# Final combine as fp32 products of 32 rows, and other places for two soft weight matrices

### Which function is being tuned?

```python
logits = x @ phi                       # 3072 x 32
d = softmax of logits over the tokens  # exp, sum + 1e-09
slot_input = (d.T @ x).reshape(E, S_per_e, D)
for e in range(E):
    h = np.maximum(slot_input[e] @ w1[e], 0.0)
    slot_out[e] = h @ w2[e]            # w1[e], w2[e]: 1.57 MB each
c = softmax of logits over the slots   # exp, sum + 1e-09
return c @ slot_out                    # 3072 x 32 times 32 x 384
```

### Which lines change?

The combine weights are transposed as they are, four tiles at once: 6 transposes of fp32 where there were 24, with two ScalarE copies behind them where there were six, and without the copies that made the parts. The slot output is replicated to four groups of 32 rows in two half-width products, and ScalarE and VectorE copy one half each. The final product of tile t is an fp32 product of 32 rows, at row group t % 4, so that four neighbouring tiles use four different row groups. The output is stored as one tile, eleven pairs, one tile. There are 14 places for soft matrices: matrices 8 and 9 are loaded before the last routed product ends, 13 gets a place of its own, and 14 and 15 reuse the first two.

```diff
+    STORES = ((0, 1), *((t, t + 2) for t in range(1, NT - 1, 2)), (NT - 1, NT))
...
-            parts_s = overlay(late, "parts_s", [P, DM], f32r)
+            s_rep = overlay(late, "s_rep", [P, DM])
...
-        c_quad = bT_area[:, 0:8 * P].rearrange("p (i t q s) -> p i t q s", i=2, t=4, q=4)
+        cT = bT_area[:, 0:G4 * P].rearrange("p (g t) -> p g t", t=P)
...
-        soft += [parts_home[:, MAT:2 * MAT], high_home[:, 0:MAT], high_home[:, MAT:2 * MAT], hid_home[:, 0:MAT],
-                 rows_home[:, 0:MAT], rows_home[:, MAT:2 * MAT]]
+        soft += [parts_home[:, MAT:2 * MAT], parts_home[:, 0:MAT], rows_home[:, 0:MAT], high_home[:, 0:MAT],
+                 high_home[:, MAT:2 * MAT], hid_home[:, 0:MAT], rows_home[:, MAT:2 * MAT]]
...
             sp.wait_ge(h_mm, 4 * E)
             load_soft(sp, 7)
+            load_soft(sp, 8)
+
+            sp.wait_ge(SA_mm, 1)
+            load_soft(sp, 9)
             sp.wait_ge(f2_mm, 2 * E)
-            load_soft(sp, 8)
-            load_soft(sp, 9)
             load_soft(sp, 10)
-
-            sp.wait_ge(S_mm, 1)
             load_soft(sp, 11)
             load_soft(sp, 12)
 
+            sp.wait_ge(S_mm, 1)
+            load_soft(sp, 13)
+
             sp.wait_ge(H_mm, 1)
-            load_soft(sp, 13)
+            load_soft(sp, 14)
             sp.wait_ge(O_mm, 1)
-            load_soft(sp, 14)
-            sp.wait_ge(H_mm, 2)
             load_soft(sp, 15)
 
-            for t in range(0, NT, 2):
-                sp.wait_ge(fin_act, t // 2 + 1)
-                sp.wait_ge(fin_dve, t // 2 + 1)
-                sp.dma_start(out_tiles[:, t:t + 2, :], outs[:, t:t + 2, :]).then_inc(out_st, 16)
+            for lo, hi in STORES:
+                sp.wait_ge(fin_act, (hi + 1) // 2)
+                if hi // 2:
+                    sp.wait_ge(fin_dve, hi // 2)
+                sp.dma_start(out_tiles[:, lo:hi, :], outs[:, lo:hi, :]).then_inc(out_st, 16)
...
-            nc.scalar.activation(parts_s[:, :], bank[6][:, 0:DM], ACT.Copy).then_inc(s_hi, 1)
+            nc.scalar.activation(s_rep[:, 0:DM // 2], bank[6][:, 0:DM // 2], ACT.Copy).then_inc(s_ready, 1)
...
-            dve.wait_ge(s_hi, 1)
-            for j in (1, 3):
-                rows = slice(NSL * j, NSL * (j + 1))
-                V.tensor_tensor(parts_s[rows, :], bank[6][rows, 0:DM], parts_s[rows, :].bitcast(fp32), ALU.subtract).then_inc(s_lo, 1)
+            dve.wait_ge(orep_mm, 2)
+            V.tensor_copy(s_rep[:, DM // 2:DM], bank[5][:, 0:DM // 2]).then_inc(s_ready, 1)
...
-            def quad_T(g):
-                pe.wait_ge(c_lo, g + 1)
-                if g >= 2:
-
-                    pe.wait_ge(cT_ready, g - 1)
-                for i in range(4):
-                    last = T.transpose(bank[g % 2][:, i * P:(i + 1) * P],
-                                       c_quad[:, g % 2, i, :, :].rearrange("p q s -> p (q s)"), ident[:, :])
-                last.then_inc(cT_mm, 1)
+            def weights_T():
+                pe.wait_ge(c_ready, 1)
+                for g in range(G4):
+                    last = T.transpose(bank[g // 4][:, g % 4 * P:(g % 4 + 1) * P],
+                                       cc[:, 4 * g:4 * g + 4, :].rearrange("p t s -> p (t s)"), ident[:, :])
+                    if g in (3, G4 - 1):
+                        last.then_inc(cT_mm, 1)
...
-                if e >= 3:
-                    quad_T(e - 3)
+                if e == 4:
+                    weights_T()
                 if e >= 1:
                     down(e - 1)
-            quad_T(G4 - 1)
             down(E - 1)
 
             pe.wait_ge(osb_ready, 1)
-            T.matmul(bank[6][:, 0:DM], fold[:, :], osb, start=True, stop=True).then_inc(orep_mm, 1)
-            pe.wait_ge(cT_ready, G4)
-            pe.wait_ge(s_lo, 2)
+            for i in range(2):
+                T.matmul(bank[6 - i][:, 0:DM // 2], fold[:, :], osb[:, i * DM // 2:(i + 1) * DM // 2],
+                         start=True, stop=True).then_inc(orep_mm, 1)
+            pe.wait_ge(cT_ready, 2)
+            pe.wait_ge(s_ready, 2)
             for t in range(NT):
                 if t >= 8:
                     pe.wait_ge((fin_act, fin_dve)[t % 2], t // 2 - 3)
-                T.matmul(bank[t % 8][:, 0:DM], parts_c[:, t, :], parts_s[:, :], start=True, stop=True).then_inc(fin_mm, 1)
+                rows = slice(NSL * (t % 4), NSL * (t % 4 + 1))
+                T.matmul(bank[t % 8][:, 0:DM], cT[rows, t // 4, :], s_rep[rows, :], start=True, stop=True,
+                         tile_position=(NSL * (t % 4), 0)).then_inc(fin_mm, 1)
```

More of the change, by code:

```diff
@@ L230, in bass_linear_attention__top1_moe__soft_moe_kernel @@
         osb = carve_low(1, DM)[:, 0, :]
-        parts_c = w1p[0][:, :, :].rearrange("p k f -> p (k f)").rearrange("p (t q) -> p t q", q=P)
         outs = home[:, 0:NT * DM].rearrange("p (t n) -> p t n", n=DM)
@@ L360, in bass_linear_attention__top1_moe__soft_moe_kernel @@
         cT_ready = sem("cT_ready")
-        c_hi = sem("c_hi")
-        c_lo = sem("c_lo")
         rc_ready = sem("rc_ready")
@@ L375, in bass_linear_attention__top1_moe__soft_moe_kernel @@
         orep_mm = sem("orep_mm")
-        s_hi = sem("s_hi")
-        s_lo = sem("s_lo")
+        s_ready = sem("s_ready")
         fin_mm = sem("fin_mm")
@@ L547, in _ @@
             load_soft(sp, 7)
+            load_soft(sp, 8)
+            sp.wait_ge(SA_mm, 1)
+            load_soft(sp, 9)
             sp.wait_ge(f2_mm, 2 * E)
-            load_soft(sp, 8)
-            load_soft(sp, 9)
             load_soft(sp, 10)
-            sp.wait_ge(S_mm, 1)
             load_soft(sp, 11)
             load_soft(sp, 12)
+            sp.wait_ge(S_mm, 1)
+            load_soft(sp, 13)
             sp.wait_ge(H_mm, 1)
-            load_soft(sp, 13)
+            load_soft(sp, 14)
             sp.wait_ge(O_mm, 1)
-            load_soft(sp, 14)
-            sp.wait_ge(H_mm, 2)
             load_soft(sp, 15)
-            for t in range(0, NT, 2):
-                sp.wait_ge(fin_act, t // 2 + 1)
-                sp.wait_ge(fin_dve, t // 2 + 1)
-                sp.dma_start(out_tiles[:, t:t + 2, :], outs[:, t:t + 2, :]).then_inc(out_st, 16)
-            sp.wait_ge(out_st, 16 * (NT // 2))
+            for lo, hi in STORES:
[3 more added lines that the diff above has]
+                sp.dma_start(out_tiles[:, lo:hi, :], outs[:, lo:hi, :]).then_inc(out_st, 16)
+            sp.wait_ge(out_st, 16 * len(STORES))
         @block.gpsimd
@@ L857, in _ @@
             act.dma_start(cc, l_tiles).then_inc(lt_in, 16)
[L859 to L867, removed]
             for e in range(E):
@@ L877, in _ @@
                     nc.scalar.activation(cc, cc, ACT.Exp).then_inc(c_ready, 1)
-                    act.wait_ge(c_ready, 1)
-                    for g in range(2):
-                        quad_high(g)
-                if e >= 3:
[L882 to L885, removed]
+                if e == 4:
+                    for i, (lo, hi) in enumerate(((0, 4), (4, G4))):
+                        act.wait_ge(cT_mm, i + 1)
+                        nc.scalar.activation(cT[:, lo:hi, :], bank[i][:, 0:(hi - lo) * P].rearrange("p (g t) -> p g t", t=P),
+                                             ACT.Copy).then_inc(cT_ready, 1)
             act.wait_ge(orep_mm, 1)
-            nc.scalar.activation(parts_s[:, :], bank[6][:, 0:DM], ACT.Copy).then_inc(s_hi, 1)
+            nc.scalar.activation(s_rep[:, 0:DM // 2], bank[6][:, 0:DM // 2], ACT.Copy).then_inc(s_ready, 1)
             act.wait_ge(rc_ready, 1)
@@ L1235, in _ @@
             V.tensor_copy(slT[:, :, :], bank[1][:, 0:KD * NSL].rearrange("p (k s) -> p k s", s=NSL)).then_inc(slT_ready, 1)
[L1237 to L1242, removed]
             for e in range(E):
```

### What did one profiled run look like?

How to read it: one execution, slowest core, us unless ns; L and a number is a source line. 1 busy time by engine, 2 the same in 40 slices (tenths; PEclk the granted TensorE clock), 3 DMA queues, 4 the chain that set the end, 5 groups by cost and what they waited for, 6 DMA issues and landing times.

```text
span 383.7 us, 9416 instructions
## 1 busy us (share of the span) xinstructions
PE 352.5 (92%) x3869; PEld 307.7 (80%) x3869; DVE 233.1 (61%) x524; ACT 160.9 (42%) x328; POOL 116.1 (30%) x139
## 2 busy tenths in 40 slices
PE   5899999999999998589999999999999998999860
PEld 5788888888888887449999999999999986444450
DVE  6666668577867779466474757575767543152170
ACT  1245345435534663125545454544465411123260
POOL 2786456648837943610010101010101011000000
PEclk9999999999999999789999999999999999599986
DMA  7799999989645600159988685454554474999258
GB/s 127 168 223 267 246 243 239 214 205 216 127 83 128 137 24 32 58 154 323 396 332 323 206 307 168 165 169 164 168 166 167 166 285 135 400 390 388 95 180 313
DMA packets 109243, 79.59 MB, mean 207 GB/s; under 512 B 78494, under 2 KB 102319, under 8 KB 109200
## 3 DMA queue, kind: packets, MB, share of 16 engines
q1 hardware_dynamic: 103344, 72.62, 63.1%
q10 hardware_dynamic: 3808, 3.67, 3.0%
q0 software_dynamic: 2048, 2.70, 2.0%
HBM read 68.15 MB, written 13.51 MB: 213 GB/s over the span
## 4 chain that ended last, share of the span: by engine, by line
PE 82%; DVE 7%; DMA 5%; issue 2%; ACT 1%; DVEq 0%; POOL 0%; SPq 0%; POOLq 0%; ACTq 0%
PE bank L1545 17%; PE bank L1582 17%; PE bank L1373 7%; PE bank L1398 5%; PE bank L1404 5%; DMA home<-in_moe_w_dram 4%; PE bank L1309 3%; PE bank L1393 3%; PE bank L1300 3%; PE bank L1319 3%; PE bank L1341 2%; PE bank L1500 2%; PE bank L1330 2%; PE bank L1624 2%; DVE home L1277 2%
## 5 line engine op out<-in xcount | busy, mean ns | idle before, releaser
L656 POOL DMA_INDIRECT slot_logits<-Lg,idu x16 | 15.3, 954 | 146.3 <-DVE Lg L1154 143.9
L1545 PE MATMUL bank<-xgTp_low,w1p_high 128*128 128x224 f32 x192 | 53.3, 278 | 1.6 <-DVE xgTp_low L1133 1.6
L1582 PE MATMUL bank<-hTp_high,w2p_low 128*128 128x224 f32 x192 | 53.3, 278 | 0.0
L1582 PE MATMUL bank<-hTp_low,w2p_high 128*128 128x224 f32 x192 | 52.7, 275 | 0.0
L1545 PE MATMUL bank<-xgTp_high,w1p_low 128*128 128x224 f32 x192 | 52.7, 274 | 0.0
L1545 PE MATMUL bank<-xgTp_high,w1p_high 128*128 128x224 f32 x192 | 52.6, 274 | 0.0
L1582 PE MATMUL bank<-hTp_high,w2p_high 128*128 128x224 f32 x192 | 52.5, 274 | 0.0
L1133 DVE TENSOR_TENSOR w2p_low<-w2s,w2p_high 128x1536 fp32r<-128x1536 f32 x16 | 28.1, 1753 | 32.2 <-ACT w2p_high L715 32.2
L1047 DVE TENSOR_TENSOR am<-bank,upper 128x512 f32<-128x512 f32 x48 | 30.9, 686 | 26.5 <-PE bank L1373 26.3
L1545 PEld LDWEIGHTS bank<-xgTp_low,w1p_high 128*128 128x128 f32 x192 | 36.9, 192 | 1.8 <-DVE xgTp_low L1133 1.8
L1582 PEld LDWEIGHTS bank<-hTp_high,w2p_low 128*128 128x128 f32 x192 | 36.8, 192 | 0.6 <-issue 0.6
(11 more groups left out here) (221 smaller groups left out, 734.7 us busy)
## 6 DMA issues: line engine op xcount, KB each, us to landing
w1s<-in_moe_w_dram SPq DMA_DIRECT2D x8, 1536.0 KB, 7.4
w2s<-in_moe_w_dram SPq DMA_DIRECT2D x8, 1536.0 KB, 6.7
home<-in_moe_w_dram SPq DMA_DIRECT2D x6, 1536.0 KB, 14.9
rin<-in_r_dram SPq DMA_DIRECT2D x24, 192.0 KB, 3.9
kin<-in_k_dram SPq DMA_DIRECT2D x24, 192.0 KB, 4.9
vin<-in_v_dram SPq DMA_DIRECT2D x24, 192.0 KB, 4.0
out_dram<-home SPq DMA_DIRECT2D x12, 384.0 KB, 4.2
w1s<-in_moe_w_dram SPq DMA_DIRECT2D x6, 512.0 KB, 5.1
```

Source lines behind the costliest of these rows:

```text
L656: g.indirect_dma_start(out=l_d, out_offset=bass.IndirectOffsetOnAxis(ap=idu[e % 2][j][0:n, :], axis=0), in_=Lg[0:n, j, e, :], in_offset=No ...
L1545: last = T.matmul(bank[2 + f // 2][:, (f % 2) * T1:(f % 2 + 1) * T1], w1p[part_w][:, kk, f * P:(f + 1) * P], xgTp[part_x][:, kk, :], start ...
L1582: last = T.matmul(out_y, w2p[part_w][:, f, kk * P:(kk + 1) * P], hTp[part_h][:, f, :], start=(f == 0 and i == 0), stop=(f == NF - 1 and i ...
```

### How long did it take before?

| what | value |
| --- | --- |
| time, median of 3 runs | 387.22 us (384.93 to 387.36) |
| time of the profiled execution | 385.44 us |
| its span in the profile | 383.7 us |
| TensorE busy | 352.5 us (92%) |
| VectorE busy | 233.1 us (61%) |
| ScalarE busy | 160.9 us (42%) |
| store of the output | 12 issues of 384 KB |

### Faster or slower?

New time over old: 0.9888, so faster.

| | before | changed |
| --- | --- | --- |
| median time | 385.53 us (7 runs, 384.93 to 387.36) | 382.31 us (7 runs, 380.05 to 382.93) |
| profiled execution | 385.44 us, span 383.7 us | 382.31 us, span 380.6 us |
| mean granted clock of it | 0.964 | 0.962 |

The ratio is 0.9888, 95% interval 0.9863 to 0.9912: the kernel became 1.1% faster. The median of before stood at 387.22 us when the prediction was made, with three runs; with seven it is 385.53 us.

The account below looks back on a forecast made before the run. The prediction took the final stage to be bound by its stores and summed 1.25 + 2.0 + 1.4 + 0.3, less 0.2, to 4.8 us off 387.2: 382.4 us, range 379.5 to 386.0.

Parts of the forecast that it names:

- The wait of 1.25 us goes: Soft experts: TensorE's idle time for the last first-layer matrix was to vanish with earlier loads, 1.25 us.
- The loads were to run some 8 us ahead: Soft-weight queue: two matrices get places free before or near the last routed product's end, putting it some 8 us ahead.
- 18 transposes fewer, 2.0 us: Combine weights on TensorE: 6 transposes instead of 24, four having taken 0.44 us, were to save 2.0 us.
- Replication of the slot output in halves, 1.4 us: Replication to first final product: two engines copying half the columns each, some 1.35 us instead of 2.76, saving 1.4 us.
- A single first tile lets the first store go 0.3 us earlier: Final stage: storing one tile first was to bring the first store forward and gain about 0.3 us.
- The stage is bound by its stores, and the final products hide there: Final stage: stores set its 15.3 us from first issue to end; dearer final products, 10.5 us, should hide.
- The 218 ns per instruction: Final products: three times 73 ns, from the attention's 64-row products, for each of 48 instructions, 10.5 us in all.
- the 0.2 us allowed: Final stage: the slower first final product was to cost 0.2 us, subtracted from the gains.
- The rival, that the 32-row products run one after another: Final stage: 48 times 330 ns, 15.8 us, about 20 at a lower clock; kernel 389 us; no chance of its own.

### Why the time came out where it did

**Main cause.** The kernel went from 385.53 to 382.31 us (ratio 0.9888, 0.9863 to 0.9912) because the soft-expert stage became 3.57 us shorter and the way from there to the first final product 1.31 us shorter, while the fp32 final products stayed hidden behind the stores (16.99 and 16.97 us from the first of them to the end). In the stage the removed wait and the removed transposes work together. The wait is that of up(7), the first-layer products of the last soft expert, for their weights, matrix 14. With the early loads alone, added to the kernel before, the stretch to the first final product became 1.47 us shorter. The other 2.1 us are the transposes. With the old places and loads put back into the changed kernel, up(7) started 33.24 us after the last routed product, nearly as before (33.01 us), and not at 31.25 us: matrix 14 then lands as late as ever, and what TensorE saves ahead of it only lengthens the wait. That kernel took 384.77 us in the median and 382.01 us at its fastest, where the changed kernel's fastest run took 380.05 us.

**The wait of 1.25 us goes: right, and slightly small.** It is gone from the chain. The chain had put 14.81 us on the transfer, and reading TensorE's own idle time in place of it was what kept 14.8 us out of the sum. The loads were to run some 8 us ahead: matrix 14, issued at 336.75 us with 14.3 us to landing, came 27.0 us after the last routed product and so 6 us earlier than before, less than expected and still 4.2 us ahead of up(7). With the wait went 0.2 us of refill, as up(7) takes 1.29 us on the chain behind other products and 1.50 us after a gap; 1.47 us were measured.

**18 transposes fewer, 2.0 us: right.** TensorE had 2.79 us of them (five times 0.44 and a last 0.59), now 0.66 us: 2.1 us less. But the sum listed this term as if it stood alone. Three of the six groups lay ahead of up(7), 1.32 us, and all six new transposes do, 0.66 us, so without the early loads 0.66 us, about a third of the saving, would have been waited away.

**Replication of the slot output in halves, 1.4 us: right.** Measured 1.3 us (2.76 to 1.46 us from its start to the first final product): ScalarE's copy 0.33 us, VectorE's 0.36 us, where there had been 0.49 and 1.15 us one after another.

**A single first tile lets the first store go 0.3 us earlier: wrong, by its whole size.** With twelve stores of two tiles put back into the changed kernel the stretch from the first product to the end was 16.86 us, with the single tile 16.97 us. Tiles 0 and 1 lie in different row groups and come out together: VectorE starts on tile 1 at 364.59 and ScalarE on tile 0 at 364.61, so that waiting for both delays the first store by only 0.07 us (1.65 and 1.58 us after the first product).

**The stage is bound by its stores, and the final products hide there: right in kind, with their cost per instruction estimated too high.** From the first store's issue to the end it was 15.3 us before, 15.4 us changed and 15.2 us with the twelve stores of two. The 218 ns per instruction came from the 64-row products of the attention; 6.22 us for 48 is 130 ns, waits for free banks included. A first product is dearer by more than the 0.2 us allowed: at 2.4 GHz ScalarE starts 0.98 us behind it, and 0.51 us behind the fp32r product in the kernel before with only the early loads added. There the stage took 16.6 us. So with its first products at 2.4 GHz the old final stage is 0.4 us shorter than the new one, and the even 16.99 to 16.97 us owe something to the 1.2 GHz that the kernel before was granted from 366.7 to 370.0 us.

**The rival, that the 32-row products run one after another, did not come true, and was priced too low.** It had 389 us. With all 24 products in one row group the kernel took 398.53 us: 620 ns an instruction, at 1.2 GHz from 1.4 us into the stage on. The Trainium skill, page "TensorEngine Tiling (Array Packing)", section Key Properties, says that different tiles of the array can load weights and multiply in parallel; the trace agrees (130 ns an instruction in four row groups, 620 in one, of which the clock is a factor of two). The Trainium skill, page "TensorE: Matmul & The Clock Gate", section "The mechanism" of its Part 3, says that a weight load overlaps running products only where the row group differs; by that rule the loads of one group come between the products, and the trace agrees: 15.1 us of weight loads and 14.3 us of idle time ahead of them fill the 29.7 us, against 2.1 us of idle time in four groups.

**The total.** The forecast was 4.8 us of gain from 387.2 us, 382.4 us in all. The part that the diff touches gained 4.90 us, of which 0.4 us is the clock just named. The terms behind it erred both ways: the first store gave nothing of its 0.3 us, and the first final product cost 0.47 us and not 0.2, while the refill, the transposes and that clock gave more than was forecast. The medians differ by 3.2 us. That the forecast time came out so near is luck: a start too high by 1.7 us and a gain too large by 1.6 us cancelled. The missing gain lies in a stage that both kernels share and the prediction did not look at: the first routed expert's 72 first-layer products took 8.30 us in the profile of before and 9.93 us in that of the changed kernel, at a granted clock of 0.51 for part of them. Neither the new loads nor the new products are needed for it. In the changed kernel with the old places and loads, and in the kernel before with the early loads alone, the same products took as long:

```profile
173.69 9.93 PE bank L1517 x72
```

```profile
173.67 9.93 PE bank L1547 x72
```

The runs of either kernel lie in two groups some 2 us apart. Of 21 further runs of before, 11 took 384.7 to 385.3 us and 10 took 386.8 to 387.6 us; of the changed kernel one took 380.05 us (mean clock 0.966) and six 381.7 to 382.9 us (0.957 to 0.962). With stores of two tiles it fell apart likewise: 380.38 and 380.49, 382.54 and 382.87 us. Group against group the change is worth 4.8 us both times (384.87 against 380.05 us, 387.11 against 382.35 us, medians of the groups; the first pair rests on a single run of the changed kernel), as forecast. The start of the forecast, 387.22 us, was of the upper group; the median of seven runs of before, 385.53 us, and its profile are of the lower, those of the changed kernel of the upper. So the mixture of the groups accounts for the missing 1.6 us, and the luck is that the three runs at the start and the seven of the changed kernel both had their median in the upper one. That the slower first routed expert is what makes the upper group is likely, but not shown, as no profile of before in its upper group was kept; and whether the change makes the upper group likelier or seven runs merely fell so stays open.

### What carries over to other kernels?

Where transfers run as one unbroken queue, the last needed landing comes no earlier because the engine that waits for it works faster: here 33.0 and 33.2 us after the last routed product. Start some of them earlier (here two of 1.57 MB each), and only then is time saved on the engine ahead of that landing worth its face value. A chain of waits puts a transfer's whole flight on its line (14.81 us here); read the consumer's own idle time beside it (1.25 us). Products with only 32 rows of contraction could be issued in fp32 here because neighbouring ones used different row groups (130 ns an instruction); in one group alone they cost 16.2 us more. They also used different banks, and no run shows what that is worth. And where the runs of a kernel lie in two groups, compare group with group before a gain is called missing.

### What did the runs show of the hardware that was not expected?

A stream of fp32 products of 32 rows in a single row group kept TensorE busy without a pause for 29.7 us, and from 1.4 us on was granted 1.2 GHz throughout (0.50 from 366 to 394 us). The same 48 instructions in four row groups ran at 2.4 GHz (1.00 from 363.6 to 370.0 us). Being busy without a gap was not enough to keep the high level. It is not shown that the single row group is the reason: the full-height fp32r products of the kernel before with the early loads alone also fell to 1.2 GHz, within 2.4 us of their start (0.71 from 368 to 370 us, 0.50 from 370 to 372 us).

In the changed kernel with the old loads, idle time of 2.03 us before the first-layer products of the last soft expert was followed, about 1 us after they had started, by a stretch at 1.2 GHz up to about 362 us, which cost 1.8 us more; so in this one profile a stall of 2 us cost nearly twice itself. The Trainium skill, page "TensorE: Matmul & The Clock Gate", section "HAM oscillation — how this bites in real kernels", tells of a kernel with longer waits for transfers, after each of which the array runs at half clock. The trace of the kernel with the old loads shows the same after a shorter wait (0.50 from 359 to 361 us), while the kernel before, with 1.25 us of idle time at the same place, was granted 1.00 from 355.2 to 363.3 us.
